# Attention and two MoE stages on one core: value products of all head pairs together, sinks as one stacked fp32r product, a loop of six tiles

## The chip, the core and the metric

The kernel runs on one core of a Trainium2 chip. A core has TensorE (PE in the profile, with its weight loads as PEld), VectorE (DVE), ScalarE (ACT), GpSimd (POOL) and SyncE (SP), which run separate instruction streams and meet through semaphores. The metric is device time in microseconds; lower is better. A difference below about 0.2% can't be told from none with this kernel.

## What is computed

```python
def _attn_ref(q, k, v, n_sink, window):          # (4, 8, 768, 64); 4 sinks, window 128
    scores = scale * np.matmul(q, k.transpose(0, 1, 3, 2))
    keep = is_sink | in_window                   # rel >= 0 and rel < window
    scores = np.where(keep, scores, -1000000000.0)
    scores = scores - np.max(scores, axis=-1, keepdims=True)
    a = np.exp(scores)
    a = a / (np.sum(a, axis=-1, keepdims=True) + 1e-09)
    return np.matmul(a, v)

def _moe_ref(x, w_in, w_out, g_ln):              # x: 3072 x 512, w_in: 512 x 1024
    h = x @ w_in
    e = np.exp(h - h.max(-1, keepdims=True))
    solu = h * (e / (e.sum(-1, keepdims=True) + 1e-09))
    ln = (solu - mu) / np.sqrt(var + 1e-06) * g_ln
    return ln @ w_out

def _moe2_ref(x, w_gate, w1, w2):                # 8 experts
    expert_idx = np.argmax(x @ w_gate, axis=1)
    # each token goes through one expert: gate * (relu(x @ w1[e]) @ w2[e])
```

## The kernel before

There are 24 tiles of 128 tokens, six to a batch (NQ = 6), and each tile has 8 heads, taken as four pairs p = 0 to 3. Scores of a tile are 128 x 260 per head: 128 keys of the tile before, 4 sink keys and the tile's own 128 keys. Products that need more precision than one fp32r pass are split into a high and a low part: `KH` and `KL` for keys, `WIH` and `WIL`, `WOH` and `WOL` for weights, `xTh` and `xTl`, `LTh` and `LTl` for activations.

The first stage is a software pipeline. `iteration(t, ...)` exists once per engine and works on three tiles at once: attention of tile a = t + 1, the first MoE product M1 (L1256, 24 products) and the solu with its layer norm for tile t, the second product M2 (L1282, 48 products) of tile t - 1, and the routing of tile t - 2. Iterations -1, 0 and 1 are written out, then a hardware loop runs two iterations at a time up to t = 21, then the last ones follow. Inside an iteration the order on each engine is the order of the code; nothing reorders it. After the stage follow the routing tables and the expert stage (from L1409 on), which the change does not touch.

The chain of one iteration: TensorE makes scores of two heads (`qk`, L1195 and L1196) into two PSUM banks; VectorE adds the mask and takes the maximum (L841, `scm`, four slots); ScalarE takes the exponential into `prob` with the row sum (L599); VectorE adds 1e-9 (L850, `guard`) and takes reciprocals (L858); GpSimd multiplies (`normalise`, L433, one instruction per head); TensorE transposes (`flip`, L1205 and L1206); ScalarE moves the result to `pts` (L607, two slots); TensorE multiplies with the values (`pv`, L1220 and L1222). At the end the probabilities of the sinks are copied together (L441), transposed (L1229), moved (L614) and multiplied with the sink values `vs` (L1236, fp32, four products). Then ScalarE moves x to `xTh` (L621), VectorE makes `xTl` (L866) and M1 of the next iteration can start. Meanwhile the solu output is made on VectorE (L892, statistics L896 to L908), normalised on GpSimd (L446, L449, L454), and transposed (`flip_solu`, L1297) in two halves, with the sink product in between; ScalarE and VectorE move it to `LTh` and `LTl` (L640, L912).

Other work that lies in the same queues: ScalarE and GpSimd split the keys of tile t + 2 (`split_k_high`, L582; `split_low`, L426, written to `KL`), ScalarE and VectorE the queries (L590, `split_q_low`, L964). VectorE's `choose` (L921 to L935) finds the expert, `position` (L953 to L959) the place in the expert's list; TensorE's `rank` helps with it. GpSimd's `send_row` (L462, an indirect DMA) writes the token's row there and first waits for `position`. VectorE's `take_mask` (L829) copies the mask of the tile after next out of six stored masks.

## Time and profile before

| | us |
|---|---|
| median of 3 runs | 946.87 |
| range of the runs | 945.84 to 947.25 |
| span of the profiled execution | 944.4 |
| stretch 90.0 to 519.6 us (the loop) | 429.6 |
| TensorE busy in that stretch | 414.3 |
| VectorE, ScalarE, GpSimd busy in that stretch | 307.3, 249.8, 217.4 |

The profile is of one execution. Its own time outside the span is not recorded; the span is 2.5 us below the median of the runs. Times in a timeline count from the start of the span. A row gives the start, the length, the engine and line, the operation with output and inputs, and in brackets how long the engine had been idle and what released it. Matmul records overlap each other, so spacing of starts says more than their lengths.

### The profile page before, as it was taken

Reading aid. Unit: us, or ns where it says so; the run is one execution under the profiler, and the core shown is the slowest. Engines: PE = TensorE matmul, PEld = TensorE weight load, DVE = VectorE, ACT = ScalarE, POOL = GpSimd, SP = SyncE. Lnnn points to the kernel's source line nnn. Section 1 sums busy time; section 2 is a strip of 40 time slices with the busy share of each in tenths; the row PEclk is TensorE's granted clock in tenths of the full one; section 3 lists DMA queues with packets and bytes.
Section 4 is the critical chain, followed back from the end, with each engine's and each line's share of the span. In section 5 each row is a group of like instructions: output and inputs, shape, how many; then the busy total and the mean of one; then the engine's idle time right before and its main releaser. Section 6 shows DMA issues by size and latency. Waiting matters only on the chain.

```text
span 944.4 us, 20023 instructions
## 1 busy us (share of the span) xinstructions
PE 874.2 (93%) x5445; PEld 725.3 (77%) x5446; DVE 498.8 (53%) x1563; ACT 439.8 (47%) x1027; POOL 421.0 (45%) x502
## 2 busy tenths in 40 slices
PE   4799999999999999999999739999999999997995
PEld 3478888888888788887888638888888888876884
DVE  4986677777776677777776753131132311333110
ACT  5665565565655565565654404232242422443221
POOL 5865444544545544544544443325042330617500
PEclk9999999999999999999999969999999999997998
DMA  9622233222232233322200546334143331537110
GB/s 276 176 79 69 71 86 99 75 67 67 67 81 67 67 94 83 84 68 67 67 33 23 190 142 206 120 108 148 35 160 100 135 118 40 178 102 254 45 36 20
DMA packets 38599, 94.61 MB, mean 100 GB/s; under 512 B 5549, under 2 KB 7597, under 8 KB 38576
## 3 DMA queue, kind: packets, MB, share of 16 engines
q1 hardware_dynamic: 30240, 74.10, 27.1%
q0 software_dynamic: 4160, 12.61, 3.5%
q10 hardware_dynamic: 4176, 7.63, 3.0%
q8 instruction: 9, 0.15, 0.1%
q14 instruction: 14, 0.11, 0.0%
HBM read 79.61 MB, written 15.76 MB: 101 GB/s over the span
## 4 chain that ended last, share of the span: by engine, by line
PE 67%; issue 11%; DVE 9%; ACT 4%; POOL 4%; DVEq 1%; DMA 1%; ACTq 1%; POOLq 0%; SPq 0%
PE HB L1424 16%; PE bank L1445 11%; PE XB L1282 11%; PE bank L1449 5%; PE HB L1256 4%; PE bank L1220 3%; PE bank L1434 3%; PE bank L1236 2%; PE HB L1297 2%; PE bank L1195 2%; PE bank L1222 2%; PE bank L1205 2%; ACT prob L599 1%; PE bank L1206 1%; PE bank L1411 1%
## 5 line engine op out<-in xcount | busy, mean ns | idle before, releaser
L433 POOL TENSOR_SCALAR prob<-prob,rinv 128x260 f32<-128x260 f32 x192 | 110.9, 588 | 205.5 <-DVE rinv L858 205.4
L599 ACT ACTIVATE prob<-scm,nmax 128x260 f32<-128x260 f32 x192 | 96.8, 506 | 86.9 <-DVE nmax L841 85.6
L1166 DVE TENSOR_TENSOR hTl<-bank,hTh 128x512 fp32r<-128x512 f32 x56 | 38.7, 691 | 185.5 <-ACT hTh L796 181.4
L552 POOL DMA_INDIRECT out<-yr,ids x28 | 28.6, 1020 | 164.9 <-issue 164.6
L607 ACT COPY pts<-bank 128x512 f32<-128x512 f32 x96 | 55.6, 579 | 83.2 <-PE bank L1206 83.0
L791 ACT ACTIVATE hbuf<-HB 128x512 f32<-128x512 f32 x56 | 33.5, 598 | 125.2 <-PE HB L1424 125.2
L1195 PE MATMUL bank<-KH,qs 128*128 (+1 forms) x192 | 61.7, 340 | 26.4 <-DVE nmax L841 14.9
L841 DVE CUSTOM_DVE_ANT_0 scm<-bank,mask_now 128x260 f32<-128x260 f32 x192 | 75.0, 423 | 9.5 <-PE bank L1196 4.3
L912 DVE TENSOR_TENSOR LTl<-HB,LTh 128x512 fp32r<-128x512 f32 x48 | 33.1, 689 | 86.9 <-ACT LTh L640 86.8
L528 POOL TENSOR_TENSOR WL<-est,WH 128x1024 fp32r<-128x1024 f32 x32 | 76.4, 2387 | 2.7
L526 POOL TENSOR_SCALAR WH<-est 128x1024 fp32r<-128x1024 f32 x32 | 33.6, 1051 | 89.1 <-DMA est<-w 89.0
L1445 PE MATMUL bank<-WH,hTh 128*128 128x512 f32 x224 | 64.3, 409 | 5.2 <-POOL WL L528 5.2
L809 ACT ACTIVATE yr<-bank,gates 128x512 f32 x28 | 19.3, 689 | 106.1 <-PE bank L1449 101.2
L1424 PE MATMUL HB<-WH,x2h 128*128 128x512 f32 x224 | 62.8, 403 | 4.8 <-DVE x2l L1152 2.6
L1282 PE MATMUL XB<-WOL,LTh 128*128 128x260 f32 x384 | 66.1, 296 | 0.0
L426 POOL TENSOR_TENSOR KL<-kraw,KH 128x1056 f32 (+1 forms) x24 | 60.0, 2500 | 7.4 <-ACT KH L582 6.2
L1424 PE MATMUL HB<-WL,x2h 128*128 128x512 f32 x224 | 63.0, 404 | 0.0
L1424 PE MATMUL HB<-WH,x2l 128*128 128x512 f32 x224 | 62.4, 401 | 0.0
L1445 PE MATMUL bank<-WL,hTh 128*128 128x512 f32 x224 | 62.1, 400 | 0.0
L1195 PEld LDWEIGHTS bank<-KH,qs 128*128 128x128 f32 x192 | 37.3, 194 | 31.2 <-issue 27.2
L1282 PE MATMUL XB<-WOH,LTl 128*128 128x260 f32 x384 | 60.1, 290 | 0.0
L1282 PE MATMUL XB<-WOH,LTh 128*128 128x260 f32 x384 | 57.7, 293 | 1.4 <-DVE LTl L912 1.4
(166 smaller groups left out, 2149.5 us busy)
## 6 DMA issues: line engine op xcount, KB each, us to landing
est<-w SPq DMA_DIRECT2D x64, 512.0 KB, 4.2
kraw<-kT SPq DMA_DIRECT2D x48, 264.0 KB, 4.3
qraw<-qT SPq DMA_DIRECT2D x48, 256.0 KB, 5.2
xs<-routed ACTq DMA_DIRECT2D x29, 257.0 KB, 2.6
vt<-v SPq DMA_DIRECT2D x24, 256.0 KB, 2.7
routed<-padrow SPq DMA_DIRECT2D x8, 257.0 KB, 3.4
wst<-w_in SPq DMA_DIRECT2D x4, 512.0 KB, 7.1
wso<-w_out SPq DMA_DIRECT2D x4, 512.0 KB, 7.1
```

The costliest lines, as they stand in the source:

```text
L426: pool.tensor_tensor(KL[:, :, cols], kraw[par][:, :, :], KH[:, :, cols], ALU.subtract).then_inc(k_low, 1)
L433: pool.tensor_scalar(prob[:, h, :], prob[:, h, :], rinv[:, h:h + 1], 1.0, ALU.mult, ALU.mult).then_inc(normed, 1)
L528: pool.tensor_tensor(WL[par][:, c, :], est[c % STAGE][:, :], WH[par][:, c, :], ALU.subtract).then_inc(ew_lowp, 1)
L599: act.activation(prob[:, h, :], scm[:, h % 4, :], ACT.Exp, bias=nmax[:, h:h + 1], scale=-1.0, accum_out=esum[:, h:h + 1]).then_inc(exped, 1)
L607: act.copy(pts[:, p % 2, :], PT[:, :]).then_inc(pt_out, 1)
L841: dve.tensor_tensor_reduce(out=scm[:, h % 4, :], in0=S[h % 2][:, 0:WIN], in1=mask_now[:, par, :], scale=-SCALE, scalar=3e38, op0=ALU.add, ...
L1166: dve.tensor_tensor(hTl[:, j * DM:j * DM + DM], S[j][:, :], hTh[:, j * DM:j * DM + DM], ALU.subtract).then_inc(hT_low, 1)
L1195: pe.matmul(S[h % 2][:, 0:WIN], qs[par][:, h, :], KH[:, h, window_of(i)], start=True, stop=False)
L1282: op = pe.matmul(XB[:, n, 0:XH], x[:, P * c:P * c + P], w[:, c, n * XH:n * XH + XH], start=(k, c) == ("hh", 0), stop=(k, c) == ("lh", FC - 1))
L1424: op = pe.matmul(HB[:, n * DM:n * DM + DM], x[:, P * c:P * c + P], w[par][:, c, n * DM:n * DM + DM], start=(k, c) == ("hh", 0), stop=(k, c ...
L1445: pe.matmul(OT[:, :], hTh[:, P * f:P * f + P], w[:, DC + f // 2, (f % 2) * DM:(f % 2) * DM + DM], start=(j == 0 and k == "hh" and c == 0), ...
L1449: op = pe.matmul(OT[:, :], hTl[:, P * f:P * f + P], WH[par][:, DC + f // 2, (f % 2) * DM:(f % 2) * DM + DM], start=False, stop=(f == FC - 1))
```

## The change

- TensorE no longer makes the value products of a pair right after that pair's probabilities have come back: `pv` of all four pairs follow each other behind the last M2 product and the transpose of the sinks. `pts` has a slot for each pair. M2 is cut into 18, 18 and 12 products with one `flip` between.
- The sink probabilities are stacked in three groups of 32 rows (high, high, low part), the sink values as high, low, high, and one fp32r product of 96 rows replaces the fp32 one. GpSimd's copy becomes two copies and a subtraction; once per batch ScalarE and VectorE split the sink values, which arrive by three DMAs.
- VectorE writes masked scores straight into `prob` and ScalarE takes the exponential in place; `scm` is gone. The wait for the transposes of the tile before moves from ScalarE to VectorE.
- The hardware loop covers six iterations and runs three times; t = 20 and 21 are written out. The mask is then fixed in the code, three masks are stored instead of six, and `take_mask` is gone.
- On GpSimd the order within an iteration changes: `send_row` comes ahead of normalise 2, and `split_low` of the keys ahead of normalise 3.

```diff
@@ GpSimd @@
-                pool.tensor_copy(sinkp[:, 0:H * NS].rearrange("p (h s) -> p h s", h=H), prob[:, :, P:P + NS]).then_inc(sink_copied, 1)
+                for r in range(2):
+                    high = sinkp[:, SK * r:SK * r + SK].bitcast(F32R).rearrange("p (h s) -> p h s", h=H)
+                    pool.tensor_copy(high, prob[:, :, P:P + NS]).then_inc(sink_copied, 1)
+                pool.wait_ge(sink_copied, SINK_STEPS * a + 1)
+                stand(pool)
+                pool.tensor_tensor(sinkp[:, 2 * SK:3 * SK].rearrange("p (h s) -> p h s", h=H), prob[:, :, P:P + NS],
+                                   sinkp[:, 0:SK].rearrange("p (h s) -> p h s", h=H), ALU.subtract).then_inc(sink_copied, 1)
...
-                    if i is not None and not first:
-                        split_low(t + 2, par, i)
                     if not first:
                         normalise(t + 1, 1)
                     if second:
                         out_low(0)
+                if row:
+                    send_row(t - 2, par)
+                if att:
                     if not first:
                         normalise(t + 1, 2)
                     if second:
                         out_low(1)
-                if row:
-                    send_row(t - 2, par)
-                if att:
+                    if i is not None and not first:
+                        split_low(t + 2, par, i)
                     normalise(t + 1, 3)
                     copy_sinks(t + 1)
...
-            with pool.Fori(1, NT // 2 - 1) as u:
+            with pool.Fori(0, LOOPS) as u:
+                for j in range(NQ):
+                    iteration(pool.snap(NQ * u + (2 + j)), j % 2, (4 + j) % NQ, True, True, True)
@@ ScalarE @@
-                    if h == 2 * p and (not isinstance(a, int) or a > 0):
-
-                        act.wait_ge(transposed, HP * (a - 1) + p + 1)
-                        act.wait_ge(sink_copied, a)
-                    act.activation(prob[:, h, :], scm[:, h % 4, :], ACT.Exp, bias=nmax[:, h:h + 1], scale=-1.0,
+                    act.activation(prob[:, h, :], prob[:, h, :], ACT.Exp, bias=nmax[:, h:h + 1], scale=-1.0,
...
+                act.copy(vs[0:3 * SK, :], vsraw[0:3 * SK, :]).then_inc(vs_high, 1)
@@ VectorE @@
-                    if not isinstance(a, int) or H * a + h >= 4:
-                        dve.wait_ge(exped, H * a + h - 3)
+                    if h == 2 * p and (not isinstance(a, int) or a > 0):
+
+                        dve.wait_ge(transposed, HP * (a - 1) + p + 1)
+                        dve.wait_ge(sink_copied, SINK_STEPS * a)
                     stand(dve)
-                    dve.tensor_tensor_reduce(out=scm[:, h % 4, :], in0=S[h % 2][:, 0:WIN],
-                                             in1=mask_now[:, par, :],
+                    dve.tensor_tensor_reduce(out=prob[:, h, :], in0=S[h % 2][:, 0:WIN],
+                                             in1=mask[:, min(i, NMASK - 1), :],
...
+                dve.tensor_tensor(vs[low, :], vsraw[low, :], vs[low, :], ALU.subtract).then_inc(vs_low, 1)
@@ TensorE, iteration @@
-                if att:
-                    pv(a, 0, par)
                 if row:
                     rank(t - 2)
...
                 if x2:
-                    m2(t - 1, 0, 12)
-                if att:
-                    pv(a, 1, par)
...
+                    m2(t - 1, 0, 18)
                 if att:
                     flip(a, 2)
...
+                    m2(t - 1, 18, 36)
                 if att:
                     flip(a, 3)
...
-                    m2(t - 1, 41, 48)
+                    m2(t - 1, 36, 48)
                 if att:
                     flip_sinks(a)
-                    pv(a, 3, par)
+                    for p in range(HP):
+                        pv(a, p, par)
```

GpSimd, the first of the loop's iterations, before. L433 is `normalise` (two heads a row), L426 `split_low`, L462 `send_row`, ISA and REGISTER_ALU are waits and register steps:

```order
L433 TENSOR_SCALAR prob<-prob,rinv 128x260 x2
L424 ISA
L426 ISA
L426 TENSOR_TENSOR KL<-kraw,KH 128x8x132
L430 REGISTER_ALU
L433 TENSOR_SCALAR prob<-prob,rinv 128x260 x2
L430 REGISTER_ALU
L433 TENSOR_SCALAR prob<-prob,rinv 128x260 x2
L458 ISA
L459 ISA
L460 ISA
L462 DMA routed<-xrow,posu 25600x514
```

and now, where L435 is `normalise`, L428 `split_low` and L470 `send_row`:

```order
L435 TENSOR_SCALAR prob<-prob,rinv 128x260 x2
L466 ISA
L467 ISA
L468 ISA
L470 DMA routed<-xrow,posu 25600x514
L432 REGISTER_ALU
L435 TENSOR_SCALAR prob<-prob,rinv 128x260 x2
L426 ISA
L428 TENSOR_TENSOR KL<-kraw,KH 128x8x132
L432 REGISTER_ALU
L435 TENSOR_SCALAR prob<-prob,rinv 128x260 x2
```

The keys' subtraction moved from behind normalise 0 to between normalise 2 and 3 and the row's DMA from behind normalise 2 to ahead of it; the second fence begins with normalise 1.

TensorE at the end of an iteration of the loop, before. L1282 is M2, L1229 the transpose of the sinks, L1220 and L1222 the value products, L1297 `flip_solu`, L1236 the sink product:

```order
L1282 MATMUL XB<-WOH,LTl 128x260 x7
L1227 REGISTER_ALU
L1229 MATMUL bank<-ident,sinkp 128x128
L1211 REGISTER_ALU
L1220 MATMUL bank<-pts,vt 64x128
L1222 MATMUL bank<-pts,vt 64x128
L1220 MATMUL bank<-pts,vt 64x128
L1222 MATMUL bank<-pts,vt 64x128
L1295 ISA
L1297 MATMUL HB<-ident,ubuf 128x128 x4
L1234 ISA
L1236 MATMUL bank<-sinkpT,vs 128x128 x4
```

and now, from the transposes of the last pair (L1216, L1217) to the first value products (L1231, L1233), of which 16 follow each other:

```order
L1216 MATMUL bank<-ident,prob 128x128
L1217 MATMUL bank<-ident,prob 128x128
L1293 MATMUL XB<-WOL,LTh 128x260 x4
L1293 MATMUL XB<-WOH,LTl 128x260 x8
L1238 ISA
L1240 MATMUL bank<-ident,sinkp 128x128
L1224 ISA
L1231 MATMUL bank<-pts,vt 64x128
L1233 MATMUL bank<-pts,vt 64x128
L1231 MATMUL bank<-pts,vt 64x128
L1233 MATMUL bank<-pts,vt 64x128
L1231 MATMUL bank<-pts,vt 64x128
```

Twelve M2 products instead of seven lie behind the last pair's transposes, and 16 value products instead of four behind the sinks' transpose.

## Rows read from the trace of the kernel before

**Rows 1.** Table of stages: start:end, length, busy us per engine, granted clock, DMA.

```profile
90.00:519.60 429.60, 414.31 (x3135) 356.56 (x3133) 307.30 (x1104) 249.76 (x680) 217.38 (x306) 1.00 0.27 70
```

**Rows 2.** TensorE's timeline: start, length, work; three M1 starts and one wait.

```profile
310.31 1.18 PE L1256 MATMUL HB<-WIH,xTh 128*128 128x512 f32 x4
...
317.08 0.39 PE L1195 MATMUL bank<-KH,qs 128*128 x1 [1.47 <-DVE nmax L841]
...
332.22 1.19 PE L1256 MATMUL HB<-WIH,xTh 128*128 128x512 f32 x4
...
352.91 0.49 PE L1256 MATMUL HB<-WIH,xTh 128*128 128x512 f32 x1
```

**Rows 3.** VectorE's timeline over the same two iterations.

```profile
314.24 2.36 DVE L935 TENSOR_SCALAR onehot<-iota,lgst 128x8 bf16<-128x8 f32 x1 [0.21 <-DVE lgst L929]
...
321.52 0.14 DVE L959 CAST posu<-pw 128x1 uint32<-128x1 f32 x1
...
336.36 0.23 DVE L935 TENSOR_SCALAR onehot<-iota,lgst 128x8 bf16<-128x8 f32 x1
...
342.34 0.14 DVE L959 CAST posu<-pw 128x1 uint32<-128x1 f32 x1
...
345.84 0.15 DVE L858 RECIPROCAL rinv<-rden 128x2 f32<-128x2 f32 x1
...
346.43 1.33 DVE L964 TENSOR_TENSOR qs<-qraw,qs 64x1024 fp32r<-64x1024 f32 x1
```

**Rows 4.** GpSimd's timeline over the same iterations, and after the loop.

```profile
314.14 2.43 POOL L426 TENSOR_TENSOR KL<-kraw,KH 128x1056 f32 x1 [0.22 <-ACT KH L582]
...
335.37 0.94 POOL L433 TENSOR_SCALAR prob<-prob,rinv 128x260 f32<-128x260 f32 x2 [4.93 <-DVE rinv L858]
336.43 2.49 POOL L426 TENSOR_TENSOR KL<-kraw,KH 128x1056 f32 x1
...
343.52 1.11 POOL L462 DMA_INDIRECT routed<-xrow,posu  x1 [0.66 <-issue]
346.21 1.90 POOL L433 TENSOR_SCALAR prob<-prob,rinv 128x260 f32<-128x260 f32 x2 [1.58 <-DVE rinv L858]
...
349.71 1.51 POOL L454 TENSOR_SCALAR ubuf<-ubuf,pw 128x512 f32<-128x512 f32 x2 [0.21 <-POOL pw L449]
...
545.46 1.10 POOL L462 DMA_INDIRECT routed<-xrow,posu  x1 [0.17 <-issue]
546.60 1.06 POOL L526 TENSOR_SCALAR WH<-est 128x1024 fp32r<-128x1024 f32 x1
```

**Rows 5.** TensorE's timeline around a value visit and around the sink product.

```profile
301.52 1.11 PE L1282 MATMUL XB<-WOH,LTl 128*128 128x260 f32 x8
...
303.86 0.64 PE L1282 MATMUL XB<-WOL,LTh 128*128 128x260 f32 x4
...
305.02 0.74 PE L1282 MATMUL XB<-WOL,LTh 128*128 128x260 f32 x4
...
330.33 1.06 PE L1236 MATMUL bank<-sinkpT,vs 128*128 128x128 f32 x8
331.22 0.60 PE L1297 MATMUL HB<-ident,ubuf 128*128 128x128 f32 x4
```

**Rows 6.** VectorE's and GpSimd's timelines at 41 us.

```profile
41.01 2.05 DVE L879 TENSOR_TENSOR lnst<-lnst 128x1 f32<-128x1 f32 x1
...
40.66 2.38 POOL L468 TENSOR_TENSOR WOL<-wso,WOH 128x1024 fp32r<-128x1024 f32 x1
```

**Rows 7.** DMA parts of the page: an instruction queue, and an issue's landing time.

```profile
q8 instruction: 9, 0.15, 0.1%
...
vt<-v SPq DMA_DIRECT2D x24, 256.0 KB, 2.7
```

**Rows 8.** Table of stages, as in rows 1, of two stretches of the prologue.

```profile
37.00:41.00 4.00, 2.20 (x18) 1.28 (x16) 3.06 (x7) 2.22 (x9) 3.57 (x4) 1.00 0.01 5
41.10:44.50 3.40, 3.40 (x12) 1.43 (x12) 3.33 (x8) 2.88 (x8) 2.90 (x4) 0.50 0.12 21
```

155 lines of the change are left out of this document (75 added, 80 removed).

## The prediction

> **What bounds the kernel now.** I read the table of stages first: between 90.0 and 519.6 us, where attention and the first MoE run in one loop, TensorE is busy 414.31 of 429.60 us at the full clock [rows 1]. So the loop looks bound by TensorE, and whatever takes products away looks like a gain. Next I took the length of an iteration from TensorE's timeline: the first product of M1 (L1256) starts at 310.31, 332.22 and 352.91 us [rows 2]. Two iterations take 42.60 us, 21.3 us each, one of 21.91 and one of 20.69. I call the start of that product the iteration's zero. The longer one has a hole of 1.47 us before the scores (L1195), which wait for VectorE's mask [rows 2]. VectorE is late there because a compare over eight numbers (L935) took 2.36 us at 314.24; at 336.36 the same instruction took 0.23 [rows 3]. In the first case GpSimd's subtraction for the keys' low part (L426, 2.43 us) had started at 314.14, in the second it started only at 336.43 [rows 4]. The reader should see two things. GpSimd and VectorE stop each other. And an iteration is also a chain: M1's start, VectorE's masks and reciprocals, GpSimd's normalisation (L433), the last transposes, the value and sink products, x moved out, the next M1. GpSimd is busy only 217.38 us of the stretch, but in a chain its slack counts only at the point where it lies.
>
> **Part 1, TensorE's own work.** The value products stand in four places. In M2's stream eight products show 1.11 us and four 0.64, so one costs (1.11 − 0.64) / 4 = 0.12. Four that start at 303.86 are done feeding at 304.34; then comes a value visit; four more start at 305.02 and take 0.74 instead of 0.64 [rows 5]. The visit costs 305.02 − 304.34 + 0.10 = 0.78 us. Its eight records run two by two, and at the 0.11 us per record of the sink product (0.89 us for eight, 330.33 to 331.22 [rows 5]) four steps would be 0.44. Three of four visits lose this surcharge: 3 × 0.34 = 1.0 us. The sink product goes from eight records to four. No fp32r product of 128 columns is in the trace; its bounds are the 0.12 us of one of 260 columns and the 0.11 us per record that stands there, so four take 0.44 to 0.48 and save 0.43. A loss I exclude, as the records halve. With the 1.47 us hole gone in every other iteration (0.73 on average), TensorE alone would need 21.3 − 1.0 − 0.43 − 0.73 = 19.1 us.
>
> **Part 2, GpSimd's queue.** This decides. GpSimd's order was normalise 0, keys' low part, normalise 1, normalise 2, send the row, normalise 3. It becomes normalise 0, 1, send the row, normalise 2, keys' low part, normalise 3. The send waits for the routed position (posu, L959), and all behind it waits too. The chain from an iteration's zero:
> - To L959: 342.34 − 332.22 = 10.1 us in one iteration; in the other 321.52 − 310.31 = 11.2, of which L935's stretch was 2.1, so 9.1 without it [rows 2, 3]. Neither will meet L426 now. I take 9.5.
> - To the end of the send: 343.52 − 342.34 = 1.18 to the DMA's record, and from such a record at 545.46 to the next GpSimd instruction at 546.60, whose data had long been there, 1.14 [rows 3, 4]. Together 2.3, to 11.8. If the engine is free while the record runs, it is 1.2.
> - Normalise and hand over to L426: 336.43 − 335.37 = 1.06 [rows 4]; 1.1, to 12.9. These results used to be there before the send.
> - L426: 2.43 us, to 15.3. The reciprocal that normalise 3 needs came at 345.84, 13.6 after zero, about 13.0 with the gain to L959 [rows 3]. So GpSimd, no longer VectorE, is last here.
> - Normalise 3: 1.90 us for two instructions that take 0.94 at 335.37, because VectorE's subtraction for the queries (L964, 1.33 us at 346.43) comes in between [rows 3, 4]. I expect the same meeting again: an instruction of VectorE with two operands in SBUF (L879 at 41.01) took 2.05 us over a single column while a subtraction of GpSimd ran from 40.66 for 2.38 [rows 6]. L908, ahead of L964, is of that form, so both wait for L426 and are released together with normalise 3. To 17.2. If L964 comes second, 16.3.
> - To the next zero: the last two transposes 0.25, twelve M2 products instead of seven 1.42, the sinks' transpose 0.2, four value groups in a row 0.2 + 4 × 0.44 = 1.95, four transposes of the solu output 0.44, and from the sink product to the next M1 332.22 − 330.33 less the 0.43 saved, 1.46 [rows 2, 5]. Sum 5.7, to 22.9; with the ends rounded up, 23.0.
>
> So the iteration becomes 23.0 us against 21.3: plus 1.7. TensorE has 19.1 us of work in it and idles nearly 4, before the transposes of pairs 2 and 3. It happens in the 20 iterations t = 2 to 21, which have both a row to send and keys to split: plus 34 us.
>
> The Trainium skill, SBUF — State Buffer, section Who interferes with whom, says that a VectorE instruction with two SBUF inputs is held by a GpSimd instruction that reads SBUF, and that the first to start keeps the port for its whole length. The 2.05 us of L879 agree [rows 6]. By the rule normalise 3 ends at 17.2; a port that both could use at once would let L908 and L964 finish early, for 16.3 and the lower end of A below.
>
> **Part 3, the rest.** The sinks' copy on GpSimd grows by two instructions and a wait, about 0.6 us, ahead of the normalised solu output (L454). The first half of that comes 349.71 + 0.76 − 348.11 = 2.4 us after normalise 3 [rows 4], so 3.0 now, against 0.25 + 1.42 + 0.2 + 1.95 = 3.8 on TensorE: hidden, with 0.8 to spare; without that cover it would cost 0.6 an iteration. The mask copy vanishes, but it stood behind everything else on VectorE, which is busy 307.30 of 429.60 us [rows 1]: nothing. The exponential in place takes as long as before, and VectorE's new wait for the transposes of the tile before was met long ago. The sink values' high and low parts come once in six iterations, 0.6 us on ScalarE and 0.7 on VectorE, at a point where GpSimd is later anyway: nothing. Their three DMAs have six iterations to land. Iteration 1 has no row to send, but its keys' low part now lies ahead of normalise 3 and runs until about 12.5: plus 1. Iteration 22 has no keys to split and keeps its length within 0.3. Prologue: leftover masks and a stalled mask copy vanish, but the keys' subtraction moves against VectorE's weight subtractions; −1 to +1. The expert stage is untouched.
>
> The longer loop body is branched back twice. Its instructions may have to be fetched again; the whole run before fetched only 9 packets of one instruction queue, and no row prices a wait for one. The nearest is the landing of a value tile, 2.7 us [rows 7]; twice that, so 0 to 5, I take 1.
>
> The Trainium skill, Runtime: NRT & Kernel Launch, section Instruction fetch mechanics, says that code streams ahead in order and that a taken branch to a target outside the window stalls. By it the loop would pay a fetch on each of the two branches; no row here shows such a stall.
>
> Sum: 944.4 + 34 + 1 + 1 = 980.4 us of span. The median of the runs lies 2.5 us above the profiled span (946.87 against 944.4), so 983.
>
> **The rivals.**
> - **A, the forecast:** the send and L426 ahead of the last normalisations set the chain. Own bounds: 0.9 less per iteration if L964 comes second (965), 0.5 more if a reciprocal is caught behind both normalisations (993). Chance 0.62.
> - **B, half of it:** the engine is free during the send's record: 23.0 − 1.1 = 21.9 us, 961; with L964 second too 21.0, 943. For it: only one spacing of that kind stands in the rows; against it: that spacing is the record's own length. Chance 0.17, of it 0.07 faster, 0.03 the same, 0.07 slower.
> - **C, faster:** the keys' subtraction fits into GpSimd's idle time, and the chain is VectorE's again. The place is the wait of normalise 3: reciprocal at 13.0, both instructions until 14.3, 5.8 more make 20.1 us, 1.2 less than now: 925; at TensorE's floor of 19.1 it is 905. It decides once L426 ends before 13.0, which asks for L959 at 13.0 − 2.4 − 1.1 − 2.3 = 7.2 instead of 9.5. Chance 0.10.
> - **D, slower still:** TensorE's holes bring its clock down. From 37.0 to 41.0 us it was busy 2.20 of 4.00 us, and from 41.1 to 44.5 the granted clock was 0.50, 1.2 GHz [rows 8]. Such a stretch of 3.4 us loses up to 1.7 us if it falls on the tail: 1017 in every iteration, 994 in one of three. Chance 0.11.
>
> **How the numbers follow.** The likeliest is A, 983. The range leaves out C and the lower end of B below, and half of D above: 948 to 1003. A measurement of this kernel can tell 0.2%, about 2 us, from no change. Faster 0.17 (C and part of B), same 0.03, slower 0.80 (A, D, the rest of B).
>
> **What would show it.** In the profile after: M1 starts 23 us apart, no longer one long and one short; L935 always near 0.23 us; L908 stretched to over 1 us; GpSimd back to back from the send to normalise 3; TensorE waiting before the transposes of pairs 2 and 3, over 3 us an iteration together, and no longer before the scores; the sink product near 0.45 us. I would be wrong if TensorE stays over 95% busy in the loop, if normalise 2 starts before the send's record ends, or if L426 ends before 13 us.

## The result and the profile after

| | before | after |
|---|---|---|
| median, us | 946.36 | 1013.76 |
| range of 4 runs | 945.84 to 947.25 | 1013.29 to 1022.86 |
| span of the profiled execution | 944.4 | 1012.5 |

The ratio is 1.0737 (95% interval 1.0709 to 1.0765): slower by 67 us where 36 were forecast. The direction was right, the time lies outside the range. TensorE made fewer products (5349 matmul records against 5445), and the clock and the instruction queues changed. From the page of the changed kernel:

```profile
PE 873.7 (86%) x5349; PEld 729.2 (72%) x5350; DVE 513.5 (51%) x1543; ACT 440.5 (44%) x1031; POOL 426.9 (42%) x538
...
PEclk9999999999999999999999996899999999998998
...
q8 instruction: 34, 0.56, 0.3%
q14 instruction: 47, 0.39, 0.1%
...
L1216 PE MATMUL bank<-ident,prob 128*128 128x128 f32 x192 | 58.2, 315 | 79.2 <-POOL prob L435 77.5
```

q8 carried 9 packets before [rows 7], q14 14. L1216 is the first transpose of a head (L1205 before); TensorE waits 77.5 us in front of it for GpSimd's normalisation. Now one iteration, t = 11, on TensorE; L1267 is M1 (L1256 before):

```profile
300.62 1.20 PE L1267 MATMUL HB<-WIH,xTh 128*128 128x512 f32 x4
...
312.54 0.30 PE L1216 MATMUL bank<-ident,prob 128*128 128x128 f32 x1 [1.56 <-POOL prob L435]
...
316.84 0.33 PE L1216 MATMUL bank<-ident,prob 128*128 128x128 f32 x1 [1.32 <-POOL prob L435]
...
318.26 0.33 PE L1216 MATMUL bank<-ident,prob 128*128 128x128 f32 x1 [0.99 <-POOL prob L435]
...
320.18 0.45 PE L1231 MATMUL bank<-pts,vt 128*64 128x128 f32 x4
...
322.54 0.65 PE L1247 MATMUL bank<-sinkpT,vs 128*128 128x128 f32 x4
323.02 0.62 PE L1308 MATMUL HB<-ident,ubuf 128*128 128x128 f32 x4
...
324.19 0.98 PE L1267 MATMUL HB<-WIH,xTh 128*128 128x512 f32 x3
```

The iteration takes 324.19 − 300.62 = 23.57 us (before 21.91 and 20.69 in turn [rows 2]), with 3.87 us of waiting before the transposes of the last two pairs. The sink product takes 323.02 − 322.54 = 0.48. VectorE and GpSimd in the same iteration; L963 was L959, L854 was L850, L862 was L858, L968 was L964:

```profile
309.58 0.15 DVE L963 CAST posu<-pw 128x1 uint32<-128x1 f32 x1
...
314.00 1.32 DVE L854 TENSOR_SCALAR rden<-esum 128x2 f32<-128x2 f32 x1
...
315.94 0.15 DVE L862 RECIPROCAL rinv<-rden 128x2 f32<-128x2 f32 x1
...
316.31 0.18 DVE L912 TENSOR_TENSOR lnst<-lnst 128x1 f32<-128x1 f32 x1
316.52 1.34 DVE L968 TENSOR_TENSOR qs<-qraw,qs 64x1024 fp32r<-64x1024 f32 x1
```

```profile
310.66 1.11 POOL L470 DMA_INDIRECT routed<-xrow,posu  x1 [2.86 <-DVE posu L963]
311.82 1.04 POOL L435 TENSOR_SCALAR prob<-prob,rinv 128x260 f32<-128x260 f32 x2
312.83 2.46 POOL L428 TENSOR_TENSOR KL<-kraw,KH 128x1056 fp32r<-128x1056 f32 x1
316.30 1.91 POOL L435 TENSOR_SCALAR prob<-prob,rinv 128x260 f32<-128x260 f32 x2 [1.01 <-DVE rinv L862]
```

GpSimd was ready for normalise 3 at 315.29, 14.7 us after zero, and then stood for 1.01 us, because VectorE's reciprocal came at 315.94. It was late since the guard ahead of it, two numbers a row that take 0.17 us elsewhere, had taken 1.32: it ends when L428 ends. Iteration 11 is the mild case (so are 5 and 17); in the other iterations of the loop the guard takes 2.7 to 3.1 us. The view of its line (number, then shortest, median and longest in ns, all four pairs together):

```profile
L854 DVE TENSOR_SCALAR rden<-esum x96: 155/169/3055, 13.2 to 582.6; 128x2 f32<-128x2 f32 x96
```

Two iterations in the loop are long, 25.78 and 28.24 us, and two more of 25.98 and 28.31 six tiles later: the iterations beside each jump back. The first jump on TensorE, and on VectorE:

```profile
221.90 0.28 PE L1207 MATMUL bank<-KL,qs 128*128 128x260 f32 x1
224.49 1.49 PE L1267 MATMUL HB<-WIH,xTh 128*128 128x512 f32 x4 [2.30 <-issue]
...
230.34 0.39 PE L1206 MATMUL bank<-KH,qs 128*128 128x260 f32 x1 [1.00 <-DVE nmax L845]
```

```profile
226.39 0.43 DVE L845 CUSTOM_DVE_ANT_0 prob<-bank,mask 128x260 f32<-128x260 f32 x1 [3.60 <-issue]
```

"issue" means that nothing in the profile released them. And twelve times in the loop TensorE ran at half clock for 3.4 us; the table of stages of one such stretch and of the 4.2 us ahead of it, in which TensorE had waited for pair 3 (columns as in rows 8, the granted clock third from the right):

```profile
341.30:344.70 3.40, 2.97 (x14) 2.97 (x15) 0.03 (x1) 0.59 (x1) 2.77 (x8) 0.51 0.00 0
337.00:341.20 4.20, 2.44 (x19) 2.00 (x17) 4.13 (x7) 0.44 (x1) 3.19 (x3) 1.00 0.02 4
```

### The profile page after: what moved, and what is told of

The parts are those of the page before. It is cut to its first block and busy times, and to the rows that moved or that the text cites. A ratio compares the mean times of both kernels' runs of the same rounds, so it can differ in the third digit from the quotient of the medians.

```text
span 1012.5 us, 19037 instructions
## 1 busy us (share of the span) xinstructions
PE 873.7 (86%) x5349; PEld 729.2 (72%) x5350; DVE 513.5 (51%) x1543; ACT 440.5 (44%) x1031; POOL 426.9 (42%) x538
## 5 line engine op out<-in xcount | busy, mean ns | idle before, releaser
L435 POOL TENSOR_SCALAR prob<-prob,rinv 128x260 f32<-128x260 f32 x192 | 111.8, 594 | 224.6 <-DVE rinv L862 223.6
L1216 PE MATMUL bank<-ident,prob 128*128 128x128 f32 x192 | 58.2, 315 | 79.2 <-POOL prob L435 77.5
L600 ACT ACTIVATE prob<-prob,nmax 128x260 f32<-128x260 f32 x192 | 96.9, 506 | 68.2 <-DVE nmax L845 67.7
L1216 PEld LDWEIGHTS bank<-ident,prob 128*128 128x128 f32 x192 | 27.6, 144 | 102.8 <-POOL prob L435 51.7
L845 DVE CUSTOM_DVE_ANT_0 prob<-bank,mask 128x260 f32<-128x260 f32 x192 | 75.4, 425 | 28.6 <-issue 12.4
L854 DVE TENSOR_SCALAR rden<-esum 128x2 f32<-128x2 f32 x96 | 65.2, 679 | 13.0 <-ACT prob L600 12.7
L1206 PE MATMUL bank<-KH,qs 128*128 128x260 f32 x192 | 58.8, 326 | 13.9 <-POOL mask L385 10.7
L1293 PE MATMUL XB<-WOH,LTl 128*128 128x260 f32 x384 | 64.6, 306 | 0.0
```

The lines of the kernel that those rows point to most:

```text
L435: pool.tensor_scalar(prob[:, h, :], prob[:, h, :], rinv[:, h:h + 1], 1.0, ALU.mult, ALU.mult).then_inc(normed, 1)
L600: act.activation(prob[:, h, :], prob[:, h, :], ACT.Exp, bias=nmax[:, h:h + 1], scale=-1.0, accum_out=esum[:, h:h + 1]).then_inc(exped, 1)
L845: dve.tensor_tensor_reduce(out=prob[:, h, :], in0=S[h % 2][:, 0:WIN], in1=mask[:, min(i, NMASK - 1), :], scale=-SCALE, scalar=3e38, op0=AL ...
L854: dve.tensor_scalar(rden[:, cols], esum[:, cols], 1e-9, None, ALU.add).then_inc(inv_step, 1)
L1206: pe.matmul(S[h % 2][:, 0:WIN], qs[par][:, h, :], KH[:, h, window_of(i)], start=True, stop=False)
L1216: pe.transpose(PT[:, 2 * j * P:2 * j * P + P], prob[:, h, 0:P], ident[:, :])
```

## The experiments

Sixteen kernels ran. Where a time is set against the kernel before, the runs of that kernel on the same chip had medians of 944.9 to 945.7 us.

### GpSimd's order alone: undone, half undone, and done alone

First the order of GpSimd's queue undone in the changed kernel (`send_row` and `split_low` back at their old places):

```diff
+                    if i is not None and not first:
+                        split_low(t + 2, par, i)
                     if not first:
                         normalise(t + 1, 1)
...
-                if row:
-                    send_row(t - 2, par)
-                if att:
                     if not first:
                         normalise(t + 1, 2)
...
-                    if i is not None and not first:
-                        split_low(t + 2, par, i)
+                if row:
+                    send_row(t - 2, par)
+                if att:
                     normalise(t + 1, 3)
```

> The changed kernel with GpSimd's old order inside an iteration (keys' low part behind normalise 0, the row sent behind normalise 2); all else as changed. Theory Q (GpSimd's queue sets the chain): clean iterations fall from 23.5 us to 21.3 to 22.5 us (reciprocal at 13, normalise 3 with L964 in between until about 15.3, tail 6.0; VectorE's one-hot compare may stall again), so 1013 less 20 to 44: 970 to 993. Rival T (the value products behind each other make the tail long and that alone is the loss): no change, 1013. Rival F (TensorE's own work): 920 to 935.

Measured: 1012.84 us (1011.23 to 1016.20), ratio 1.0718 (1.0682 to 1.0754), no gain. Theory Q's number falls, but the edit did not leave the queue alone: the guard was now free, and the one-hot row, eight numbers, was held instead, in nearly every iteration:

```profile
L939 DVE TENSOR_SCALAR onehot<-iota,lgst x22: 231/2369/2386, 80.5 to 591.9; 128x8 bf16<-128x8 f32 x22
```

(Columns as above; here from 60 to 600 us.) The clock took part as well. In 11 of the 20 iterations a half-clock stretch fell on the tail, the part behind normalise 3; away from the jumps these took 24.3 to 25.2 us (once 26.7), the others 22.5 to 23.2. At about 1.5 us each that is some 16 us, an estimate, and without them the run would be close to theory Q's upper end. Then only the send moved back:

```diff
-                if row:
-                    send_row(t - 2, par)
-                if att:
                     if not first:
                         normalise(t + 1, 2)
                     if second:
                         out_low(1)
+                if row:
+                    send_row(t - 2, par)
+                if att:
                     if i is not None and not first:
                         split_low(t + 2, par, i)
```

> The changed kernel with only the send moved back behind normalise 2; the keys' low part stays ahead of normalise 3. Theory Q: the keys' subtraction starts 1.1 us earlier, as normalise 2 is done while GpSimd would wait for the position; 20 x 1.1 = 22 less, 991, and TensorE's wait before the transposes of pair 2 is gone. Rival: the position comes so early that nothing is gained, 1013.

Measured: 1025.43 us (1023.89 to 1026.14), ratio 1.0849 (1.0821 to 1.0876). A miss by 34 us. Normalise 3 did end earlier, 16.7 us after zero instead of 17.6, yet iteration 11 took 24.23 us: every iteration of the loop had a half-clock stretch, nearly all of them on the tail. The last run below settles that. And the order done alone, in the kernel before:

> The kernel before with only GpSimd's new order. Theory Q: normalise 3 ends at 17.2 to 17.7 us, the old tail behind it was 4.8, so 22.0 to 22.5 a iteration: 946 + 14 to 24 = 960 to 970. Rival T: the order is harmless without the long tail, and the one-hot stall is gone: 930 to 940.

Measured: 994.24 us (987.26 to 995.35), ratio 1.0492 (1.0446 to 1.0537). The order costs 49 us by itself, more than theory Q said. One-hot 0.23 us throughout, but the guard:

```profile
L850 DVE TENSOR_SCALAR rden<-esum x96: 151/170/3173, 13.4 to 564.5; 128x2 f32<-128x2 f32 x96
```

It was held in each iteration of the loop, for 2.9 to 3.2 us. And each of these 20 iterations had a half-clock stretch on its tail, where the kernel before has none in the loop (columns as in rows 8):

```profile
90.00:530.00 440.00, 409.70 (x2847) 344.41 (x2846) 308.54 (x1001) 228.67 (x617) 198.74 (x278) 0.93 0.25 66
189.40:192.60 3.20, 3.20 (x18) 2.57 (x17) 0.00 (x0) 0.85 (x2) 2.45 (x5) 0.50 0.00 0
```

From the end of normalise 3 to the next zero it took 5.8 us, in the kernel before 4.8. So undoing the order in the changed kernel gains nothing and doing it here costs 49: each order puts another small VectorE instruction beside the keys' subtraction, and in both runs half-clock stretches come on top.

### The jumps back

```diff
-            with pe.Fori(0, LOOPS) as u:
-                for j in range(NQ):
-                    iteration(pe.snap(NQ * u + (2 + j)), True, True, True, True, (3 + j) % NQ)
-            for t in range(2 + NQ * LOOPS, NT - 1):
+            for t in range(2, NT - 1):
                 iteration(t, True, True, True, True, (t + 1) % NQ)
```

and the same on the other engines.

> The changed kernel with iterations 2 to 21 written out, no hardware loop, so no branch back. Theory B (each of the two branches back waits for code to be fetched, about 7 us each): 1013 - 14 = 999. Rival: the long iterations at 198.7 to 252.7 us and 349 to 403 us come from something else, or fetching in a straight line costs the same: 1010 to 1015.

Measured: 999.12 us (998.51 to 1001.45), ratio 1.0576 (1.0547 to 1.0605), 14.6 us less than the changed kernel. The long iterations are gone and the others settle at 23.3 us (23.5 to 24.3 in the loop), but nine instead of four have a half-clock stretch on the tail and take 24.5 to 24.9. So the 14.6 us are the two gains less this loss. The opposite, the loop of six alone in the kernel before (TensorE's part, shortened):

```diff
-            with pe.Fori(1, NT // 2 - 1) as u:
-                t2 = pe.snap(2 * u)
-                iteration(t2, ...)
-                iteration(t3, ...)
+            with pe.Fori(0, (NT - 4) // NQ) as u:
+                for j in range(NQ):
+                    t2 = pe.snap(NQ * u + (2 + j))
+                    iteration(t2, (3 + j) % 2, (3 + j) % NQ, ...)
```

> The kernel before with only its main loop changed: three passes of six tiles written out, and two tiles behind them, in place of ten passes of two. The orders of all engines, the fp32 sinks, the mask copy and the separate exponentials stay. Theory L (the jump back in a long body costs by itself): the changed kernel lost about 6.9 us at each of two jumps, and writing its iterations out gave 14.6 us back, so here the time is about 946 + 14 = 960 us, with two iterations some 6 us longer than the rest. Rival M (the jump costs only where the chain of an iteration is already late by the new orders): 944 to 950 us, with no iteration longer than the others. A result at 950 to 956 means that the shorter chain hides a part of the stall.

Measured: 968.36 us (967.59 to 970.45), ratio 1.0236 (1.0216 to 1.0255): 22.6 us more, where 14 were expected. The four iterations beside the two jumps took 26.02, 25.44, 25.68 and 24.53 us, together 14.5 more than four of 21.8: theory L. That includes three half-clock stretches of 3.4 us behind the jumps. Around the first jump TensorE, and in the same stretch the instruction queues:

```profile
212.05 2.07 PE L1256 MATMUL HB<-WIH,xTh 128*128 128x512 f32 x4 [3.99 <-issue]
```

```profile
q14 instruction: 5, 0.04, 1.4%
q8 instruction: 2, 0.03, 1.4%
```

Seven instruction packets within 11 us, at the jump. Between 130 and 500 us the kernel before has not one, and the changed kernel written out (with one more edit, below) has 42 and no stall:

```profile
q8 instruction: 21, 0.34, 0.4%
q14 instruction: 21, 0.17, 0.2%
```

So code that runs straight on shows no cost, and a jump back over six iterations costs 7 us here, with the stretches behind it. The other 8 us go with the one-hot, held now in nearly all iterations (231/2360/2391 ns), where the loop of two held it in every second: 16 iterations at 21.8 us instead of 21.3. Before, the keys' subtraction started 0.1 us ahead of the one-hot or after it [rows 3, 4]; what shifts it in the longer loop was not traced.

### Old orders, rest of the change kept

```diff
+                if att:
+                    pv(a, 0, par)
                 if row:
                     rank(t - 2)
...
-                    m2(t - 1, 0, 18)
+                    m2(t - 1, 0, 12)
+                if att:
+                    pv(a, 1, par)
+                if x2:
+                    m2(t - 1, 12, 24)
```

and so on for the other pairs, with GpSimd's order as in the first experiment.

> The changed kernel with both orders of the kernel before: GpSimd's (low part of the keys first, a row's send behind the third normalisation) and TensorE's (each pair's value product two or three steps behind its own softmax). What stays of the change is the stacked fp32r sinks, the loop of six with fixed masks and the exponential in place. Theory G (what is left once GpSimd's order is undone, 1012.8 us, is the grouping: the tail from the last normalisation has all four value groups in it, 1.95 us where it had 0.5, and normalise waits for nothing else): 946 + 14 for the jumps back - 20 x 0.4 for the shorter sink product = about 952 us, 945 to 960. Rival S (the fp32r sinks, the masks read in place or the exponential in place carry the loss): above 985 us, near the 1012.8 of GpSimd's order undone alone.

Measured: 973.45 us (972.63 to 974.95), ratio 1.0297 (1.0277 to 1.0318). Between the theories. The one-hot is held here too (median 2.37 us), and the iterations beside the jumps are about as long as with the loop of six alone (24.8 to 25.7 us). Against that run, 968.36 us, this one is 5.1 us slower although its sink product is shorter; why was not traced.

### The held instruction

```diff
-                cols = slice(2 * p, 2 * p + 2)
-                dve.tensor_scalar(rden[:, cols], esum[:, cols], 1e-9, None, ALU.add).then_inc(inv_step, 1)
+                for h in (2 * p, 2 * p + 1):
+                    op = dve.tensor_scalar(rden[:, h:h + 1], esum[:, h:h + 1], 1e-9, None, ALU.add)
+                op.then_inc(inv_step, 1)
```

> The changed kernel, with the small number that guards the denominators (two columns in one VectorE operation) added by two operations of one column each; the values are the same. In the changed kernel that operation took 1317 ns where it lay beside GpSimd's low part of the keys, while operations on one column there took their usual 60 to 180 ns. Theory P (VectorE's two-column operation is one of those that stand still as long as GpSimd's tensor operation runs; a one-column one is not): no guard over 200 ns, the last reciprocal at about 13.9 us of an iteration in place of 15.3, normalise 3 straight behind the low part of the keys, at about 14.9 in place of 15.7, so 0.7 to 0.8 us an iteration, and 20 x 0.75 = 15: about 998 us (990 to 1004). Rival V (whatever VectorE starts beside that GpSimd operation is held, whatever its width): the guard's first column takes 1.3 us, and the time stays at 1010 to 1017 us.

Measured: 982.38 us (981.36 to 983.55), ratio 1.0390 (1.0369 to 1.0412). The same additions, split by column, give back 31 us, twice what was expected. In iteration 11 (zero at 286.88):

```profile
300.02 0.20 DVE L854 TENSOR_SCALAR rden<-esum 128x1 f32<-128x1 f32 x2
...
300.85 0.15 DVE L863 RECIPROCAL rinv<-rden 128x2 f32<-128x2 f32 x1
...
301.21 1.12 DVE L913 TENSOR_TENSOR lnst<-lnst 128x1 f32<-128x1 f32 x1
302.36 1.49 DVE L969 TENSOR_TENSOR qs<-qraw,qs 64x1024 fp32r<-64x1024 f32 x1
```

```profile
299.41 2.45 POOL L428 TENSOR_TENSOR KL<-kraw,KH 128x1056 fp32r<-128x1056 f32 x1
301.85 0.93 POOL L435 TENSOR_SCALAR prob<-prob,rinv 128x260 f32<-128x260 f32 x2
```

Both guard columns run through beside L428, and so does the reciprocal over both columns. Normalise 3 now follows L428 at once and takes 0.93 us instead of 1.91, since VectorE's queries (L969) no longer start between its two halves: 15.9 us after zero instead of 17.6. Note L913 (L912 in the changed kernel, L908 before): one column, but two inputs in SBUF, and held for 1.12 us, until the first half of normalise 3 is done. What decides is not the width alone.

Iteration 11 is the exception again, with 5 and 17. In the other 17 of the iterations 2 to 21 L913 starts earlier beside L428, is held for 1.26 to 1.84 us and let go when L428 ends, so that the queries still stretch normalise 3. Iteration 12 (zero at 308.76):

```profile
322.25 1.26 DVE L913 TENSOR_TENSOR lnst<-lnst 128x1 f32<-128x1 f32 x1
323.55 1.40 DVE L969 TENSOR_TENSOR qs<-qraw,qs 64x1024 fp32r<-64x1024 f32 x1
```

```profile
323.40 1.90 POOL L435 TENSOR_SCALAR prob<-prob,rinv 128x260 f32<-128x260 f32 x2
```

Normalise 3 starts 14.6 us after zero and ends at 16.5, where the changed kernel has 17.5. So in most iterations the free guard takes away the wait of 1.0 us, a little more than the 0.75 expected. Of the rest of the 31 us, about 5 are the half-clock stretches on the tails of iterations 6, 12, 19 and 21, which are gone too: these became 2.2 to 2.4 us shorter, 18 and 20 between them 0.9 and 1.0.

Then the two small instructions in the kernel before, the guard by column as above and the one-hot with a second tensor input:

```diff
-                dve.tensor_scalar(onehot[:, :], iota8[:, :], lgst[:, 26:27], None, ALU.is_equal).then_inc(lg_step, 1)
+                dve.scalar_tensor_tensor(out=onehot[:, :], in0=iota8[:, :], scalar=lgst[:, 26:27], in1=ones[:, 0:E], op0=ALU.is_equal, op1=ALU.mult).then_inc(lg_step, 1)
```

> The kernel before with two small VectorE operations in another form, values as they were: the guard of the denominators by one-column operations, and the one-hot row (8 elements) by an operation with a second tensor input (times a row of ones). Before, the one-hot took 2.36 us in every second iteration, beside the low part of the keys on GpSimd, and 0.23 us in the others; the iterations took 21.94 and 20.69 us in turn. Theory P (these two forms are the ones that are held): no one-hot over 0.3 us, no alternation, 10 x 1.25 = 12 us off, about 934 us (930 to 940). Rival V (any VectorE operation that starts beside GpSimd's is held): the one-hot still takes 2.3 us, 943 to 949 us. Rival W (the one-hot is held no longer but was not what made the long iterations): one-hot 0.2 us throughout, the iterations still alternate, 943 to 949 us.

Measured: 943.61 us (942.93 to 945.52), ratio 0.998 (0.997 to 0.999), a miss; the second input gets it held as long:

```profile
L936 DVE SCALAR_TENSOR_TENSOR onehot<-iota,lgst,ones x24: 225/227/2457, 78.3 to 547.6; 128x8 bf16<-128x8 f32 x24
```

So by column as well:

```diff
+                for e in range(E):
+                    op = dve.tensor_scalar(onehot[:, e:e + 1], iota8[:, e:e + 1], lgst[:, 26:27], None, ALU.is_equal)
+                op.then_inc(lg_step, 1)
```

> The kernel before with the guard of the denominators and the one-hot row both written by operations on one column (2 and 8 of them), values as they were. The form with a second tensor input was held just as long as the first (2.45 us in ten iterations), while no one-column operation has been seen held in any run. Theory P (a one-column operation is not held by GpSimd's low part of the keys, every wider one with both ends in SBUF is): the eight take about 0.15 + 7 x 0.07 = 0.65 us in all iterations, the long iterations fall from 21.95 to about 21.0, the short ones gain or lose 0.1: 10 x 0.9 = 9 us off 945.7, about 937 us (932 to 942). Rival V (the eight are held as one was, 2.4 us): 943 to 948 us. Rival W (they are not held, but what makes the long iterations is something else of the same beat, as the posing of the row's send): one-hot under 0.8 us throughout, iterations still 20.6 and 21.9, 943 to 947 us.

Measured: 936.00 us (935.90 to 937.75), ratio 0.9908 (0.9893 to 0.9923), as theory P had it. (That no one-column operation had been held was true only of those with one input; L913 above has two.) None of the eight is held:

```profile
L937 DVE TENSOR_SCALAR onehot<-iota,lgst x192: 202/207/220, 78.5 to 541.4; 128x1 bf16<-128x1 f32 x192
```

The same in the form of the changed kernel that keeps both old orders, written out:

> What could be kept of the change: stacked fp32r sinks, fixed masks, exponential in place, with both orders of the kernel before, iterations 2 to 21 written out without a loop, and guard and one-hot by column. From the run with the old orders and the loop of six (973.4 us): two jumps back cost about 3.9 + 3.1 and the half-clock stretches behind them, 8 us or so, and the one-hot, held 2.37 us in all iterations there, makes them 21.7 to 22.9 us. Theory P with the loop gone: iterations of about 20.7 - 0.4 (sink product) + 0.2 = 20.5, mean against 21.3 before: 945.7 - 20 x 0.8 = 930 us (922 to 940), below both kernels. Rival X (written-out code brings late instructions at several places, and the tails keep the extra 0.8 us that the loop of six showed in the uneven tiles): 945 to 960 us.

Measured: 928.39 us (926.42 to 930.33), ratio 0.9817 (0.9803 to 0.9830): faster than both kernels, by 17 and by 85 us.

### Do the parts add up?

The changed kernel with guard by column and written out:

> The changed kernel with guard by column and iterations 2 to 21 written out. Each edit alone gave 31.0 and 14.3 us of the 67.7. Theory A (they add up, since one is paid at two jumps and the other in each iteration): 1013.4 - 31.0 - 14.3 = 968 us (962 to 972), and the 22 us left over the kernel before are the order of the products and of GpSimd. Rival B (a part of the gain of the guard was that of the iterations at the jumps): 972 to 982 us.

Measured: 965.96 us (964.23 to 967.44), ratio 1.0213 (1.0198 to 1.0229). They add. The kernel before with GpSimd's new order and the guard by column:

> The kernel before with GpSimd's new order alone, as in the run that took 994 us, and the guard by column. Theory P (the held guard, 1.0 to 3.2 us in each iteration, carried most of the 49 us): the last reciprocal comes at about 14.0 us of an iteration in place of 15.5, both last normalisations take 0.48 us, 1.7 us an iteration, and fewer half-clock stretches with it: iterations of about 21.9, 945.7 + 20 x 0.6 = 958 us (952 to 964). Rival T (GpSimd's 5 us between the start of the row's send and the end of the low part of the keys carry it, the guard was late by chance): 985 to 995 us.

Measured: 955.61 us (955.25 to 956.93), ratio 1.0115 (1.0099 to 1.0130). Of the 49 us that GpSimd's order cost alone, 38.6 went with the held guard. They come in two equal parts: normalise 3 ends 1.0 us earlier in each of the 20 iterations (17.4 and 16.7 us after zero in turn, with the held guard 18.3 and 17.7), and the tail is 1.0 us shorter, 4.8 us again, because the half-clock stretches are gone:

```profile
90.00:530.00 440.00, 415.68 (x3125) 353.61 (x3122) 317.98 (x1181) 250.27 (x679) 216.81 (x307) 1.00 0.26 68
```

The kernel before had gained only 2 from an unheld guard, with the second form of the one-hot. Then the grouping of the value products alone, undone behind the 965.96 and done behind the 928.39:

> The run of 966.0 us (changed kernel, iterations written out, guard by column) with TensorE's order of the kernel before: each pair's value product two or three steps behind its softmax, in place of all four in the tail. Theory G (the three value groups that the grouping put into the tail cost their full 3 x 0.49 us there, as they no longer fill holes): iterations of 22.27 - 0.8 to 1.5, so 966 - 16 to - 30, taken 949 us: what the kernel before with that GpSimd order and guard had (955.6 us) less 20 x 0.4 for the shorter sink product. Rival H (the value groups filled no hole, the products behind them wait for GpSimd as before): 962 to 968 us.

Measured: 943.99 us (942.94 to 945.09), ratio 0.9985 (0.9975 to 0.9994): the grouping costs 22.0 us.

> The run of 928.4 us (old orders, written out, guard and one-hot by column) with the value products of all head pairs together in the tail: the grouping alone. Theory G: 3 x 0.49 us more in the tail of each iteration less what the products in front gain by coming earlier, so 20.31 + 1.0 to 1.5 us an iteration, 928 + 20 to 30, taken 952 us. Rival H (the chain of the tail has slack there): 928 to 935 us.

Measured: 951.70 us (950.70 to 953.43), ratio 1.0070 (1.0053 to 1.0087): 23.3 us in the other order. The tail is longer by less than the three moved groups (3 × 0.49): with the products spread TensorE waits there for the solu output, which the four groups used to cover:

```profile
284.66 0.40 PE L1225 MATMUL bank<-pts,vt 128*64 128x128 f32 x4
285.84 0.66 PE L1300 MATMUL HB<-ident,ubuf 128*128 128x128 f32 x4 [0.79 <-POOL ubuf L462]
```

(From the run of 943.99.)

### The half clock

Ten short products of constants ahead of each wait for a head in the last two pairs, in the changed kernel:

```diff
+                    if p >= 2 and not isinstance(a, int):
+                        for k in range(10):
+                            at = P * (2 * j + k % 2)
+                            pe.matmul(PT[:, at:at + P], ones[:, :], ones[:, :], start=True, stop=True)
                     pe.wait_ge(normed, H * a + h + 1)
```

> The changed kernel with 10 short bf16 products of constants ahead of each of the four waits for a normalised head in the last two head pairs (iterations 2 to 19); they write a part of the PT bank that the transposes behind them overwrite. The changed kernel waits there 1.56 us ahead of pair 2 and 1.32 + 0.99 us around pair 3; ten such products should take 0.6 us at the full clock. Theory C (a half-clock stretch of 3.4 us starts in or behind these holes and by itself makes its iteration 1.2 to 1.5 us longer): fewer than 4 such stretches in the loop in place of 12, no iteration of 24.8 us outside the jumps, and 10 x 1.3 = 13 us less, about 1000 us (994 to 1006). Rival I (the stretches mark the holes and cost nothing by themselves, or the fillers do not keep the clock): 1010 to 1018 us. Rival O (the fillers run past the moment at which the head is ready and push the tail): 20 x 0.3 = 6 us more, about 1020 us.

Measured: 1010.51 us (1009.00 to 1011.28), ratio 1.0689 (1.0671 to 1.0707), 3 us less. The stretches went from 12 to 4, two of them beside the jumps and two in t = 20 and 21, which had no filler. Iterations 6, 12 and 19 fell from 24.84, 24.78 and 24.95 us to 23.47, 23.47 and 23.61; the other filled ones stayed. So theory C holds for a stretch on the tail, but only four of the twelve lay there (6, 12, 19 and 21, of which 21 had no filler). Four began 13 to 14 us into their iteration, where the chain waits for GpSimd, and four lay in the iterations behind a jump. Iteration 20 got a new one and took 24.87 us instead of 23.35. The same for the run with the send behind normalise 2, whose stretches nearly all lay on the tail (26 products ahead of the last pair's first head, 10 ahead of its second):

> The run with the send behind normalise 2 (1025.4 us; 22 half-clock stretches in the loop, one in each iteration, starting about 16.9 us into it), with 26 short bf16 products of constants ahead of the wait for the first head of the last pair, where TensorE waited 2.43 us, and 10 ahead of the second, where it waited 0.98 (iterations 2 to 19). Nothing in them is on the chain. There the last normalisation ends at 16.75 us of an iteration, and with the 6.0 us of an undisturbed tail the next would start at 22.8; it starts at 24.2. Theory C (the half-clock stretch on the tail is the difference): the stretches of iterations 2 to 19 vanish, these iterations take about 22.8 us, 18 x 1.4 = 25 us less, about 1000 us (994 to 1006). Rival I (the tail is long for another reason, or the fillers do not keep the clock): 1019 to 1030 us. Rival O (the fillers delay the ready heads): above 1030 us.

Measured: 998.39 us (998.20 to 1000.00), ratio 1.0553 (1.0532 to 1.0575): 27 us less, by products that compute nothing. The tables of stages, 90 to 530 us, without the filler and with it:

```profile
90.00:530.00 440.00, 367.08 (x2594) 323.21 (x2596) 267.47 (x928) 213.13 (x583) 196.82 (x299) 0.91 0.24 64
```

```profile
90.00:530.00 440.00, 400.48 (x3437) 356.86 (x3438) 286.17 (x988) 227.85 (x623) 210.68 (x317) 0.98 0.26 69
```

and TensorE of the filled one, before pair 3:

```profile
307.43 1.63 PE L1218 MATMUL bank<-ones 128*128 128x128 bf16 x26
310.01 0.33 PE L1220 MATMUL bank<-ident,prob 128*128 128x128 f32 x1 [0.95 <-POOL prob L435]
```

Granted clock 0.98 instead of 0.91, and most iterations away from the jumps take 22.7 to 23.5 us instead of 23.9 to 25.9. So 27 of the 34 us by which that run missed were the clock: its filled form takes 998, where 991 had been expected.

## Why the prediction was right in direction and wrong in size

The runs split the 67 us like this; each line but the last is one edit away from the line above:

| version | us | step |
|---|---|---|
| changed kernel | 1013.8 | |
| guard by column | 982.4 | held guard: 31.4 |
| and iterations written out | 966.0 | loop of six: 16.4 |
| and value products spread again | 944.0 | grouping: 22.0 |
| kernel before | 946.4 | the rest: −2.4 |

The rest holds GpSimd's order without the held guard, about +10.6 in the kernel before, and, against it, the fp32r sinks, the masks read in place and the exponential in place. These were not run one by one. Together, and with the iterations written out, they gave 11.6 us with the new order of GpSimd (955.6 against 944.0) and 7.6 with the old one (936.0 against 928.4). A share is that of this order of undoing: the line of the guard holds about 5 us of half-clock stretches, and of the 16.4 us about 10 lie in the four iterations beside the jumps (100.3 us, where four of the other sixteen take 90.2) and 4 in those sixteen, 22.55 us on average in the loop and 22.29 written out; why was not traced.

The forecast had 20 x 23.0 = 460 us for iterations 2 to 21; they took 493.0. Of the 33 us more, 16.3 lie in the four iterations beside the jumps (108.3 us), about 5.4 in the half-clock stretches of 6, 12, 19 and 21, and 11.2 in the other sixteen iterations, 23.7 us each without those stretches.

Point by point:

- **Part 1, TensorE's work.** Right within 0.6 us. The sink product takes 0.48 us (forecast 0.44 to 0.48), the four value groups 1.95 as forecast, and TensorE idles nearly 4 us; 23.57 less 3.87 us of waiting leaves 19.7, where 19.1 was forecast.
- **Part 2, the chain up to L426** (now L428). In iteration 11 each row came 0.5 to 0.7 us earlier than forecast: L963 at 8.96 (9.5), normalise 2 at 11.20 (11.8), L428 at 12.21 (12.9) and done at 14.67 (15.3). The send holds GpSimd for its whole record and 1.16 us from its start to the next instruction, so rival B, the free engine, is out.
- **The step that failed:** "The reciprocal that normalise 3 needs came at 345.84, 13.6 after zero, about 13.0 with the gain to L959. So GpSimd, no longer VectorE, is last here." It came at 15.3, after GpSimd, because the guard before it was held by L428. I had put the meeting on the wrong instruction: "L908, ahead of L964, is of that form". In iteration 11 L912 (the old L908) came after L428 and took 0.18 us, since the guard ahead of it had been let go only then. The evidence was there: the one-hot, held for 2.36 us [rows 3], has one input like the guard, and I had priced only instructions with two. Normalise 3 ended at 17.6; the 17.2 forecast is near it by luck, as an earlier start of GpSimd and a wait that was not forecast nearly cancel. With the guard free the forecast meeting does take place: in 17 of 20 iterations L908's successor is held and normalise 3 takes 1.90 us, ending at 16.5 in iteration 12; only in 5, 11 and 17 does it take 0.93 and end at 15.9. So the iteration was 23.5 to 24.3 us away from jumps and half-clock stretches where I said 23.0, and once the guard was free 21.9 to 23.2 in the loop, 22.3 written out. That the run with the free guard takes 982.4 us, next to the 983 of the forecast, is luck too: its ordinary iterations are shorter than forecast and the loop costs more.
- **Tail** 6.0 us (5.7). The longer copy of the sinks was hidden, as forecast. It is not with the products spread, where TensorE waits 0.79 us for the solu output.
- **Code of the longer loop.** This term failed too. It was 1 us, with bounds of 0 to 5; writing the loop out gave 14.6 us in the changed kernel as it stands and 16.4 without the held guard. The nearest row, a value tile's landing, priced one wait of one engine; at the jump TensorE and VectorE each stood with nothing that released them (2.30 and 3.60 us), and the chain goes through both.
- **Clock.** Rival D, with a chance of 0.11, did happen beside A, in twelve stretches, but only four of them lay on the tail of an ordinary iteration, about 5.4 us in all. Its price for a stretch on the tail, "up to 1.7 us", was 1.3 to 1.4. Taken as a rival it was left out of the sum of A; a cost that rises with the holes of A belongs in A.
- **Iteration 1** 21.78 us against 20.51 (plus 1 forecast), iteration 22 20.56 against 19.93, prologue within 0.3. Iteration 1 and the prologue are right; iteration 22 was to keep its length within 0.3 and grew by 0.6.

The Trainium skill, VectorE: DVE Perf Modes, section Mode 2×_2P, says that a tensor-scalar operation with both ends in SBUF can use both read ports for its one tensor, if the outermost dimension of more than one element is even, or odd and the same at both ends. The Trainium skill, SBUF — State Buffer, section Who interferes with whom, says that an operation in that mode and one with two SBUF inputs contend with GpSimd, and that one with a single SBUF input outside that mode does not. The traces agree in each case: beside the keys' subtraction a tensor-scalar of two or eight columns is held (1.32 to 3.1 and 2.37 us), one of one column is free (0.13 to 0.22), one column with two inputs is held (1.12 to 1.84), and the reciprocal over two columns (0.15) and the statistics over 512 numbers (0.68) are free. I had weighed half of the rule. The Trainium skill, Runtime: NRT & Kernel Launch, section Instruction fetch mechanics, has a taken branch to code outside the window stall; the packets at the jump and the 7 us agree, and so does the loop of two, which fetches none.

## What to carry to other kernels

List every small VectorE instruction that a long one of GpSimd can hold, by form and not by cost: a two-number addition in the chain cost 31 us, and splitting it by column gave it back. Splitting helps one with a single input; one column with two inputs was held all the same. Reordering a queue only changes which of them is caught, so split them first and reorder after. A hardware loop whose trace shows no instruction packets jumps back for nothing; price a jump back over a body that fetches at 5 to 7 us, as here, or write the code out. And ask what holes on TensorE do to its clock before you open them: what follows them may run at half speed.

## What was not expected of the hardware

- A stretch at 1.2 GHz lasts 3.4 us, seldom 6.8, and costs 1.0 to 1.5 us of an iteration where it lies on the tail (1.3 to 1.4 in the changed kernel). With GpSimd's new order in the kernel before, TensorE waited 0.66 and 0.98 us ahead of the last pair's transposes, and one such stretch followed in each of the 20 iterations. Cheap products of constants in the hole ahead raised the granted clock from 0.91 to 0.98 and took 27 us off a version.
- A jump back over six iterations costs 5 to 7 us in the iterations beside it, one over two iterations nothing that shows, while straight code with 42 instruction packets between 130 and 500 us shows no stall.
- Whether GpSimd's keys' subtraction or VectorE's one-hot starts first is decided by 0.1 us, and costs 1.25 us of the iteration [rows 2 to 4].
